# Expert tiles with the first layer two tiles ahead and h transposed off TensorE

**Profiler page.** One profiled execution on the slowest core, in us unless ns is written; L12 is line 12 of the kernel. 1 busy time (PEld: TensorE's weight loads), 2 busy tenths in 40 slices (PEclk: granted clock), 3 DMA queues, 4 the chain that ended last, 5 costly groups with the idle time before them and its releaser, 6 DMA issues.

```text
span 1009.3 us, 17631 instructions
## 1 busy us (share of the span) xinstructions
PE 984.3 (98%) x5968; PEld 852.7 (84%) x5969; DVE 495.3 (49%) x1003; ACT 435.1 (43%) x756; POOL 136.5 (14%) x171
## 2 busy tenths in 40 slices
PE   6999999999999999999999999999999999999995
PEld 5888888888888888898888988888888888888884
DVE  3653455455455456456366597554223424345553
ACT  2764444444543544534544546333223323335442
POOL 3012101001001001001000002021111211211210
PEclk9999999999999999999999999999999999999998
DMA  8523211112112012012021014146111212452830
GB/s 330 188 104 127 73 32 54 52 35 73 39 40 79 28 47 84 23 52 83 4 71 44 32 43 146 53 175 243 43 42 47 111 42 68 182 200 65 339 125 21
DMA packets 28774, 91.83 MB, mean 91 GB/s; under 512 B 4062, under 2 KB 4190, under 8 KB 23584
## 3 DMA queue, kind: packets, MB, share of 16 engines
q1 hardware_dynamic: 23904, 76.48, 21.4%
q0 software_dynamic: 4800, 14.42, 4.4%
HBM read 78.30 MB, written 13.89 MB: 91 GB/s over the span
## 4 chain that ended last, share of the span: by engine, by line
PE 90%; DVE 4%; ACT 2%; issue 2%; DMA 1%; DVEq 0%; POOL 0%; SPq 0%; ACTq 0%; POOLq 0%
PE ps L1357 25%; PE ps L1340 25%; PE ps L1446 16%; PE ps L1471 13%; PE ps L1253 3%; PE ps L1456 3%; PE ps L1261 2%; PE ps L1430 1%; PE ps L1278 1%; ACT W L692 1%; PE ps L1270 1%; DVE arena L859 1%; DMA arena<-x_rows,arena 1%; DMA arena<-table 1%; DVE W L1074 0%
## 5 line engine op out<-in xcount | busy, mean ns | idle before, releaser
L1357 PE MATMUL ps<-W,GS 128*128 128x512 f32 x1152 | 280.0, 396 | 1.8 <-DVE GS L848 1.8
L1340 PE MATMUL ps<-XS,W 128*128 128x384 f32 x1536 | 278.9, 336 | 2.1 <-DVE XS L811 1.6
L1340 PEld LDWEIGHTS ps<-XS,W 128*128 128x128 f32 x1536 | 269.4, 188 | 8.0 <-DVE XS L811 1.8
L1357 PEld LDWEIGHTS ps<-W,GS 128*128 128x128 f32 x1152 | 212.3, 188 | 51.0 <-issue 3.1
L1446 PE MATMUL ps<-W,XS 128*128 (+1 forms) x696 | 172.4, 397 | 2.4 <-DVE XS L1078 2.4
L844 DVE SCALAR_TENSOR_TENSOR arena<-ps,arena 128x384 f32<-128x384 f32 x128 | 71.1, 556 | 204.3 <-ACT arena L642 204.2
L1471 PE MATMUL ps<-W,XS 128*128 (+1 forms) x696 | 165.7, 393 | 1.2 <-DVE XS L1084 1.2
L638 ACT ACTIVATE arena<-ps 128x384 f32<-128x384 f32 x128 | 62.8, 490 | 221.7 <-PE ps L1340 189.0
L1446 PEld LDWEIGHTS ps<-W,XS 128*128 128x128 f32 x696 | 129.3, 190 | 29.7 <-issue 4.5
L1471 PEld LDWEIGHTS ps<-W,XS 128*128 128x128 f32 x696 | 128.5, 188 | 27.0 <-issue 1.4
L859 DVE CUSTOM_DVE_ANT_0 arena<-arena 128x512 bf16<-128x512 f32 x168 | 118.3, 743 | 0.0
(11 more groups left out here) (167 smaller groups left out, 591.9 us busy)
## 6 DMA issues: line engine op xcount, KB each, us to landing
arena<-w SPq DMA_DIRECT2D x32, 1024.0 KB, 6.3
arena<-kT SPq DMA_DIRECT2D x24, 256.0 KB, 2.9
arena<-qT SPq DMA_DIRECT2D x24, 256.0 KB, 3.3
arena<-v SPq DMA_DIRECT2D x24, 256.0 KB, 4.3
arena<-k SPq DMA_DIRECT2D x24, 256.0 KB, 4.4
x_rows<-arena SPq DMA_DIRECT2D x24, 256.0 KB, 4.9
arena<-w_out SPq DMA_DIRECT2D x4, 1024.0 KB, 5.0
arena<-w_in SPq DMA_DIRECT2D x3, 1024.0 KB, 5.0
```

What stands on the lines that cost most here:

```text
L1340: last = pe.matmul(ps_h[g % 2], w_in_s[a][:, g // 4, k_, (g % 4) * P:(g % 4 + 1) * P], xs[half][b][:, k_, :], start=(k_ == 0 and a + b == ...
L1357: last = pe.matmul(ps_x[s], GS[:, g % 2, a, s * P:(s + 1) * P], w_out_s[b][:, g, :], start=(g == 0 and a + b == 0), stop=(g == GF - 1 and ...
```

**Timings so far.**

| quantity | value |
|---|---|
| median of 3 runs | 1011.65 us (1011.43 to 1011.76) |
| profiled execution, its own time | 1011.04 us |
| span of the profile | 1009.3 us |
| TensorE busy over the span | 984.3 us (98%) |
| VectorE busy | 495.3 us (49%) |
| ScalarE busy | 435.1 us (43%) |
| mean granted TensorE clock | 0.995 |

**Task.**

```python
logits = x @ w_gate
expert_idx = np.argmax(logits, axis=1)
...
for e in range(E):                      # N=3072, D=512, E=8, F=1024
    mask = expert_idx == e
    xe = x[mask]
    h = np.maximum(xe @ w1[e], 0.0)
    ye = h @ w2[e]
    out[mask] = gate_w[mask, None] * ye
```

**Patch.** TensorE no longer transposes h. After the two relu copies ScalarE issues four transfers, each of which takes 256 columns of h (all 128 partitions) to 32 partitions of a new buffer `h_q`; VectorE then transposes 32x32 squares from it to the PSUM tiles that TensorE wrote before. The rows of w2 are reordered by the host to fit the new order of h's columns. `mm1` runs two tiles ahead of `mm2`; the high and low parts of x have two buffers, and y has two PSUM banks. The last two tiles have SBUF buffers and PSUM banks of their own. The scratch for dynamic transfers is set to 8192.

```diff
-        tx = [XS[:, 0, a, 0:KD * P] for a in range(2)]
+        tx = [[XS[:, 0, a, 0:KD * P] for a in range(2)], [XS[:, 1, a, FE:FE + KD * P] for a in range(2)]]
         th = [XS[:, 1, a, 0:FE] for a in range(2)]
+        h_q = GS[:].bitcast(F32).rearrange("p b a t -> p (b a t)")[:, 0:FE]
...
-        ps_tx, ps_y2 = ps[:, 0, :], ps[:, 5, :]
+        ps_tx = ps[:, 0, :]
+        ps_y2, ps_ye = [ps[:, 5, :], ps[:, 6, :]], [ps[:, 7, :], ps[:, 3, :]]
...
# ScalarE
+            def h_by_quarter(t):
+                act.wait_ge(s_relu, 2 * t + 2)
+                if not (isinstance(t, int) and t == 0):
+                    act.wait_ge(s_th, 2 * t)
+                for b in range(QT):
+                    act.dma_start(h_q[b * QL:(b + 1) * QL, :].rearrange("i (a f) -> i a f", a=QT),
+                                  h_sb[:, b * FE // QT:(b + 1) * FE // QT]).then_inc(s_hq, 16)
...
+            def tile(j, q, more=True):
+                before, after = steer(j - 1), steer(j + 2)
                 h_high(j)
+                if more:
+                    tile_x_high(j + 3, 1 - q)
+                refill(j - 1, 1, before)
+                relu(j + 2, 0)
+                relu(j + 2, 1)
+                h_by_quarter(j + 2)
+                refill(j + 2, 0, after)
...
# VectorE
+            def h_transposed(t, before=None):
+                dve.wait_ge(s_hq, 16 * QT * t + 16 * QT)
+                for n in range(2):
...
+                    squares = h_q.rearrange("p (a k l) -> p a k l", a=QT, l=QL)[:, :, 4 * n:4 * n + 4, :]
+                    dve.transpose(ps_th[n].rearrange("p (k i a) -> p a k i", a=QT, i=QL), squares).then_inc(s_th, 1)
...
+            def tile(j, q, sc, more=True):
+                before, after = steer(j - 1), steer(j + 2)
                 h_low(j)
+                if more:
+                    tile_x_low(j + 3, 1 - q)
+                h_transposed(j + 1)
+                refill(j - 1, 1, before)
+                refill(j + 2, 0, after)
                 scale_y(j, q, sc)
...
# TensorE
-            def tile(j, q, arrived, ahead=2):
-                if ahead >= 1:
-                    nvisit, npar = steer(j + 1)
-                    mm1(j + 1, 0, nvisit, npar)
-                h_transpose(j, ahead == 0)
-                if ahead >= 1:
-                    mm1(j + 1, 1, nvisit, npar)
-                if ahead >= 2:
-                    x_transpose(j + 2, q, arrived)
-                visit, par = steer(j)
-                mm2(j, visit, par)
+            def tile(j, q, arrived, more=True):
+                nvisit, npar = steer(j + 2)
+                if more:
+                    x_transpose(j + 3, 1 - q, arrived)
+                mm1(j + 2, q, 0, nvisit, npar)
+                mm1(j + 2, q, 1, nvisit, npar)
+                visit, par = steer(j)
+                mm2(j, visit, par, ps_y2[q])
...
             ending(NT0)
-            tile(final, 0, 0, 0)
+            for i, t in enumerate((prev, final)):
+                visit, par = steer(t)
+                mm2(t, visit, par, ps_ye[i])
...
-        "w2": np.ascontiguousarray(moe2_w2.reshape(E, GE, P, D).transpose(0, 2, 1, 3)).reshape(E, P, HALF),
+        "w2": np.ascontiguousarray(moe2_w2.reshape(E, QT, GE, QL, D).transpose(0, 1, 3, 2, 4)).reshape(E, P, HALF),
...
-    nc = bacc.Bacc("TRN2", target_bir_lowering=False, num_devices=1)
+    nc = bacc.Bacc("TRN2", target_bir_lowering=False, num_devices=1, dynamic_dma_scratch_size=8192)
```

More of the change, by code:

```diff
@@ L56 @@
 SHIFT = P.bit_length() - 1
+QT = 4
+QL = P // QT
 T_DECAY = 0
@@ L167, in build @@
         stage = [arena[:, at:at + HALF // 2] for at in (R_W1, R_IDX - HALF // 2)]
-        y_last = h_sb[:, 0:D]
+        y_end = [sb(f"y_end{i}", [P, D], F32)[:] for i in range(2)]
         used[0] = R_IDX
@@ L180, in build @@
         expert_i = part(E).bitcast(I32)
-        ntile_i = part(2).bitcast(I32)
+        ntile_i = part(4).bitcast(I32)
         nscat_i = part(2).bitcast(I32)
@@ L187, in build @@
         from_top, turn_e, is_first, early_n = (part(E) for _ in range(4))
-        first8, taken, dst_last = part(1), part(1), part(1).bitcast(I32)
+        first8, taken = part(1), part(1)
+        dst_end = [part(1).bitcast(I32) for i in range(2)]
         assert used[0] <= R_W1
@@ L290, in build @@
         s_m2, s_y = sem("mm2_done"), sem("y_scaled")
+        s_hq = sem("h_by_quarter")
         def at1(j):
@@ L517, in scatter @@
             def scatter(t, q):
-                pool.wait_ge(s_y, t + 1)
+                pool.wait_ge(s_y, t + 2)
                 pool.sem_inc(s_turn, 1)
@@ L533, in tile @@
                 if more:
-                    pool.wait_ge(s_tx, j + 2)
-                    gather(j + 3, 1 - q)
+                    pool.wait_ge(s_tx, j + 3)
+                    gather(j + 4, q)
                 scatter(j, q)
@@ L544, in _ @@
             gather(2, 0)
-            tile(0, 0)
-            pool.wait_ge(s_tx, 3)
+            pool.wait_ge(s_tx, 2)
+            gather(3, 1)
             pool.wait_ge(s_src, 2)
             stored(NBLK)
[L549 to L553, removed]
+            for j in range(TA):
+                if j == TA - 1:
+                    pool.wait_ge(s_idx, 2)
+                tile(j, j % 2)
             pool.wait_ge(s_tabs, 1)
@@ L561, in _ @@
                 tile(2 * i + 1, 1)
-            tile(NT0 - 2, 0)
             def ending(j):
                 with pool.If(n_tiles > j):
-                    tile(j - 1, (j - 1) % 2, j + 2 < NT)
+                    tile(j - 2, j % 2, j + 2 < NT)
                     if j + 1 < NT:
@@ L571, in _ @@
             ending(NT0)
[L572 to L578, removed]
+            for i in range(2):
+                pool.tensor_copy(dst_end[i], dst_i[:, bass.ds(final + (i - 1), 1)]).then_inc(s_jc, 1)
+            for i in range(2):
+                pool.wait_ge(s_jc, final + i)
+                pool.wait_ge(s_y, final + (i + 1))
+                pool.sem_inc(s_turn, 1)
+                pool.indirect_dma_start(out=out, out_offset=bass.IndirectOffsetOnAxis(ap=dst_end[i].bitcast(U32), axis=0),
+                                        in_=y_end[i], in_offset=None, bounds_check=bound, oob_is_err=False
+                                        ).then_inc(s_end, 16)
             for q in range(2):
                 pool.wait_ge(s_sc[q], n_sc[q])
-            pool.wait_ge(s_end, 16)
+            pool.wait_ge(s_end, 32)
         @block.scalar
@@ L692, in split_high, with tile_x_high @@
                     act.activation(dst, raw_w[:, cols], ACT.Copy).then_inc(s_out, 1)
-            def tile_x_high(t):
+            def tile_x_high(t, q):
                 act.wait_ge(s_tx, t + 1)
-                if not (isinstance(t, int) and t == 0):
-                    act.wait_ge(s_m1, 2 * t)
-                act.activation(tx[0], ps_tx, ACT.Copy).then_inc(s_uhi, 1)
+                if not (isinstance(t, int) and t < 2):
+                    act.wait_ge(s_m1, 2 * t - 2)
+                act.activation(tx[q][0], ps_tx, ACT.Copy).then_inc(s_uhi, 1)
             def relu(t, n):
@@ L711, in h_high @@
                     act.activation(th[0][:, n * 512:(n + 1) * 512], ps_th[n], ACT.Copy).then_inc(s_thi, 1)
-            tile_x_high(0)
+            tile_x_high(0, 0)
             copy_out(NBLK - 1)
@@ L720, in _ @@
             relu(0, 1)
-            tile_x_high(1)
+            tile_x_high(1, 1)
+            h_by_quarter(0)
             exp_of(late_wide[0], 2)
+            relu(1, 0)
             h_high(0)
-            relu(1, 0)
+            tile_x_high(2, 0)
             relu(1, 1)
-            tile_x_high(2)
+            h_by_quarter(1)
+            tile_x_high(3, 1)
+            relu(2, 0)
             act.wait_ge(s_sel, 1)
@@ L729, in _ @@
                            sel.rearrange("p (c t) -> p c t", t=TT), ACT.Copy, scale=tok).then_inc(s_sl, 1)
+            relu(2, 1)
+            h_by_quarter(2)
             def steer(j):
@@ L744, in refill @@
                     split_high(visit + 2, bass.ds(par, 1), which)
-            def tile(j, ahead=2, refills=True):
-                if refills and ahead >= 1:
-                    before, after = steer(j - 1), steer(j + 1)
+            def tile(j, q, more=True):
+                before, after = steer(j - 1), steer(j + 2)
                 h_high(j)
-                if refills and ahead >= 1:
-                    refill(j - 1, 1, before)
-                if ahead >= 1:
-                    relu(j + 1, 0)
-                    relu(j + 1, 1)
-                if ahead >= 2:
-                    tile_x_high(j + 2)
-                if refills and ahead >= 1:
-                    refill(j + 1, 0, after)
-            for j in range(1, TA):
-                tile(j, refills=False)
+                if more:
[5 more added lines that the diff above has]
+                refill(j + 2, 0, after)
+            for j in range(1, TA):
+                h_high(j)
+                if j > 1:
+                    tile_x_high(j + 3, (j + 3) % 2)
+                relu(j + 2, 0)
```

(148 more changed lines are left out.)

3 lines of the change are left out of this document (2 added, 1 removed).

**Effect.** Run time went up by 2.7%.

The changed kernel took 1039.23 us as the median of 4 runs (1036.63 to 1042.0), against 1011.7 us before: 1.0272 times as long, 95% interval 1.0252 to 1.0292. The forecast was 990 us. The profiled execution took 1036.63 us.

The account below looks back on a forecast made before the run. The prediction took TensorE to bound the expert tiles, at 12.24 us per weight-free tile. It summed 1011.65 - 23 for the transposes + 1.5 for the early tiles to about 990 us, range 984 to 999.

Parts of the forecast that it names:

- The saving: Expert tiles: eight transposes of h leave TensorE, 0.79 us a tile, 29 x 0.79 = 23 us less.
- Nothing is added to TensorE: Expert tiles: TensorE gets no new work, so the sum is just the 23 us taken off.
- almost a tile of slack: Transfers in expert tiles: with the first layer two tiles ahead, a late one has almost a tile to spare.
- What is added falls on engines with room: Weight-splitting stretch: VectorE busy 25.0 and ScalarE 24.0 of 50 us, about 6 us a tile, so both can take more.
- price for VectorE's two transposes: Each expert tile: two 128x512 transposes on VectorE, estimated from its 685 ns subtraction, 1.4 us a tile.
- The end: Last two second layers, sharing h buffers: each waits about 1.5 us for copies; counted zero net against the kernel before.
- The start: Early tiles, interleaved with routing work on VectorE: may give back 1 to 3 us; the sum took 1.5.
- The forecast's way to slower: ScalarE's tile: at about 1.75 us per transfer issue, 12.9 us, over TensorE's; about 1,030 us; chance of slower 0.07.

**Why the prediction was wrong.**

The forecast was 990 us; the kernel took 1039.23 us. **The main cause is that the gathers of x come too late: TensorE waited 28.2 us for them, and with each gather issued one tile earlier and nothing else changed the kernel took 1012.99 us, 26 us less.**

**The saving: right.** The forecast took 0.79 us a tile off TensorE for the eight transposes of h, 23 us in all. The undisturbed tile went from 12.24 to 11.37 us; 29 times 0.87 is 25 us.

**"Nothing is added to TensorE": true of its work, not of its waits. This is the step that failed: the sum had no term for waits on the gathers.** The forecast gave a late transfer "almost a tile of slack", and looked only at the transfers of h. The change also moved the x transposes from behind the first layer to the head of the tile, and I did not price that. Before, in a tile with weight splitting, the gather was issued at 898.08 us and its rows were needed at 909.70, 11.6 us later. After, in a normal tile, the gather of 835.08 us is needed at 841.99, 6.9 us later; in a tile with weight splitting the one of 851.96 us would have been needed at about 855.1, 3.1 us later, and the transposes began 8.95 us after its issue, beside 4 MB of weights. A gather landed after 7.7 us at worst before the change too, and TensorE waited for gathers 0.2 us in all:

```profile
898.08 1.05 POOL L513 DMA_INDIRECT arena<-x_rows,arena  x1 [0.80 <-POOL arena L510]
...
909.70 0.60 PE L1430 MATMUL ps<-small_tab,arena 128*128 128x128 f32 x4
```

```profile
DMA to landing us min/median/max: 3.3/3.5/7.7
```

After the change, the gather stands behind the scatter in GpSimd's list, the scatter behind the scaling of y, and the scaling behind VectorE's 4.5 us of splitting: with the scaling moved ahead of the first-layer split the kernel took 1017.15 us, and the gather waits fell to 9.3 us. With the bytes of h's transfers nearly removed they were still 19.8 us, and the kernel took 1031.7 us.

**"What is added falls on engines with room": failed too, as the second cause.** The forecast compared busy sums, about 6 us of each tile on ScalarE and on VectorE. Its price for VectorE's two transposes, 1.4 us a tile, was right (1.31 us). But ScalarE and VectorE work through fixed lists, and what counts is what stands ahead of h's high and low parts. Four transfer issues take ScalarE 2.5 us per tile (0.62 us each), between the relu and the weight splitting; that pushes the splitting, VectorE's splitting after it, and then the next tile's h parts, past the end of the first layer. With gathers early, TensorE still waited 24.4 us for h, and the kernel took 1012.99 us. With early gathers and only one of the four transfers of h (the kernel leaves out moving three quarters of h) it took 986.57 us and TensorE waited 6.9 us; with early gathers and all four issues but almost no bytes (it leaves out nearly all of h) 1007.99 us and 20.2 us. So three of the four issues cost about 21 us, and the bytes of h about 5 us. With early gathers, all of h moved, and the splitting of the first layer's weights put behind the next tile's parts of h, the kernel took 997.37 us, 0.9872 times the time of the kernel before. Of the kernels that compute the whole of the reference it is the only one more than 1% faster.

On these issues the Trainium skill ("DMA: Bandwidth & Descriptors", section "Issuing engines are not separate DMA queues") says that the time on the sequencer to start a transfer "is usually small relative to the DMA itself". The trace agrees in size: 0.62 us against 3.5 us to landing, both medians. The same 0.62 us, four times in a list that others wait behind, was nevertheless the larger price.

**The clock: left out.** The forecast held every matmul at its old length. Right after seven of the fourteen waits TensorE's groups of 24 matmuls took 7.1 to 7.9 us instead of 5.7: 9.3 us more in five first layers and 3.0 us more in the last two second layers. After the other seven waits, of 1.1 to 2.7 us, they kept their 5.7 us. In one of the longer groups the granted clock was 0.69 on average over 8 us after almost 6 us with no matmuls, and 1.00 in the next 6 us. The Trainium skill ("TensorE: Matmul & The Clock Gate", "Part 1: The HAM clock gate") tells of two levels, 1.2 GHz when idle and 2.4 GHz when busy; the trace agrees, as the second layer's single matmuls took 387 ns at least and 787 ns at most.

**The end: half right.** The forecast saw the last two second layers each wait about 1.5 us for copies of h, and counted nothing for it, as the kernel before had equal costs there. They waited 4.65 and 2.07 us, and ran 7.12 and 7.33 us long. Ahead of the first of them ScalarE began its copies of h at 1011.71 us, 3.2 us after the matmuls that they wait for had ended (1008.53), and the trace names no engine for that time; that it goes to the branches at the end of the tile loop is only argued.

**The start: on the safe side.** The forecast kept back 1.5 us of its 1 to 3 for the routing work beside the early tiles. No wait of TensorE shows between 641 and 696 us; the work up to the second layer of the fourth tile and the first layer of the sixth ended at 696.2 us, against 699.9 us before.

**The forecast's way to slower** was ScalarE held by its issues, but through its sum of work, at 1.75 us per issue. The engine was the right one, the measure was not: at 0.62 us per issue its sum never filled a tile, and its order did the harm. That the 1,030 us named for this case lie near the measured time is chance.

**The account.** On TensorE, waits of 28.2 + 15.8 us instead of 3.6 us are 40.4 us more; longer groups of 24 matmuls add 9.3 + 3.0 us, and the x transposes behind the gather waits, up to 1.11 us instead of 0.60, another 2.5 us; 25 us of transposes are gone: 40.4 + 12.3 + 2.5 - 25 = 30.2 us. Its last matmul ended at 1029.7 instead of 999.7 us, 30.0 us later. The spans differ by only 25.5 us (1034.8 and 1009.3), because the kernel before ran on for 9.6 us after its last matmul and the changed one for 5.1; what the kernel before did in the 4.5 us more, no row of its trace names. The medians differ by 27.5 us. With the gathers early and three quarters of h's transfer left out, the kernel took 986.57 us, near the forecast of 990: its sum has no term for the two delays, and that run lacks most of both.

**What to carry to other kernels.**

When work on the bounding engine is moved or taken away, list for every input of that engine the time from its issue to its need, before and after, and compare it with the slowest landing in the trace, not with the median; a reordered step has a new deadline even if it is not the step that the change is about. For helpers with fixed lists, look not at their busy share but at what stands ahead of the one operation that the bounding engine waits for next, and count transfer issues there, which the busy times of these profiles leave out. A short wait of TensorE can be paid twice: after seven of its fourteen waits here the matmuls ran at a lower clock, and took 12.3 us more.

**What the runs showed of the hardware.**

- ScalarE spends 0.55 to 0.62 us on most transfer issues (554 ns at least, 624 ns in the middle of 116, 1934 ns at most); issuing a transfer of 4 rows instead of 128 took nearly as long (580 ns at least, 581 ns in the middle).
- A transfer of 128 rows of 1 KB within the chip's SBUF landed after 3.5 us as a rule, and after 12.1 us at worst, issued at 851.8 to 853.8 us beside 4 MB of weight loads; a gather of 128 rows landed after 3.3 us at best and 9.6 us at worst.
- VectorE transposes 32x32 squares of 128x512 float32 from SBUF to PSUM, with a scattered output order, in 700 ns, as long as its subtraction of that size out of PSUM (685 ns).
